# Twelve early score tiles instead of nine, row maxima kept in PSUM, the last two blocks' output factors kept on chip, and no filler products behind the last expert but one

## The chip, the cores and the metric

The kernel runs on one core of a Trainium2 chip. The metric is the device time of one execution in microseconds (us). TensorE (PE in the profile) has a clock that the chip grants at one of two levels, 1.2 or 2.4 GHz; the profile shows the granted share (0.50 or 1.00).

## What is computed

Attention over 4 batches and 8 heads of pooled queries, then a layer of 8 experts over all tokens, then a second layer of experts that works on 32 slots:

```python
q_pool = q.reshape(B, H, S // 2, 2, D).mean(axis=3)          # B 4, H 8, S 1152, D 64
scores = scale * q_pool @ k^T ; scores -= max over keys ; attn = softmax ; x = attn @ v
x = 2304 x 512 tokens
...
out += P[:, e] * (relu(x @ w1[e]) @ w2[e])                   # 8 experts, 512 -> 1024 -> 512
...
logits = x @ phi                                             # 32 slots, 4 for each expert
slot_input = softmax_over_tokens(logits).T @ x
slot_out[e] = relu(slot_input[e] @ s_w1[e]) @ s_w2[e]
c = softmax_over_slots(logits) ; out = c @ slot_out
```

## The kernel before

Everything is written by hand for the five engines, each with its own instruction stream and semaphores; the order of work on each engine is the order in which the code is written.

**Attention** (`attention`) goes through the 32 heads in 16 pairs. For each pair the queries and keys are turned on PE ("turn"), and split into a high and a low half (`q_hi`, `q_lo`, `k_hi`, `k_lo`: ACT copies, DVE subtracts). Then two kinds of products run side by side. The **natural scores** ("nat", PE line L305) have queries on the partitions; they serve only to find each query's maximum. A pair has 5 tiles of queries times 3 chunks of keys, 15 nats, each read by one DVE reduction (`maxima`, L519). The **turned scores** ("s", L319 and L322) have keys on the partitions; ACT takes their exponential into `pt` (L435), GpSimd (POOL) adds these up in `acc` (L585, L588), and PE multiplies them with the values (`times_v`, L331). A pair has two halves of 9 turned scores. The nats of the next pair are mixed with the turned scores of this one (`row_phase`): one of each in turn.

When the nats of the first 3 tiles (or of the last 2) are read, DVE makes the negative maxima in three small steps (`columns`): a reduction over the chunks into `neg_max` (L526), a copy of its high part into `neg_col` (L530, CAST), and the low part by subtraction (L532, TENSOR_TENSOR). PE turns `neg_col` (`turn_max`, L276) and adds it to the turned scores. `neg_max`, `neg_part` and `neg_col` lie in SBUF.

PSUM has four places of two banks, `ring0` to `ring3`. The first three are handed out in turn to turns, nats and turned scores; each fourth piece of the mixed phase goes to `ring3`. A piece waits until what stood in its place has been read.

Before the first mixed phase there is an early list, `EARLY`: the four turns of pair 0, the first 9 nats of pair 0 with six turns of expert weights ("w2", L341) in between, and the first turn of pair 1. The queries of pair 0 are summed by DVE (`q_sum`, L547). The first mixed phase then has 10 nats (6 of pair 0, 4 of pair 1) and 9 turned scores, the second 11 nats and 9 turned scores, later ones 9 or 6 nats and 9 turned scores.

**The first expert layer** (`mixtures`, L1119) runs over 9 blocks of 2 token tiles. At the end of each block the softmax over slots of its 256 tokens is made, turned, and kept in `c_near` (`keep_c`, L1527); for all blocks but the last it is then written to DRAM (`c_far`).

**The tail.** 16 loads of 2 MB bring the second layer's weights (`load_expert`, L987 to L993); the last is cut in four. `second_product` (L1277) uses the last 8. Behind the products of experts 2 to 6 stand filler products into a bank that nobody reads (`BUSY_AT`, L1282). Then the factors of blocks 0 to 7 come back from DRAM in one transfer (L1013, started when `half_in` says that the second of those four pieces has landed), and the output is made in 8 rounds: product (L1305), copies of half the columns on ACT (L1422) and half on DVE (L1598), and a DMA to `out` (L1017). `ROUNDS_OF` lists them as (first token tile, count); a round waits for the copies of the round two before it.

## Time and profile before

| | us |
|---|---|
| median of 3 runs (lowest, highest) | 1744.32 (1743.85, 1747.2) |
| the profiled execution's own time | 1744.18 |
| its span, first to last instruction | 1742.4 |

PE is busy for 1706.2 us of the span (98%), DVE for 1023.9 (59%), ACT for 775.1 (44%), POOL for 418.7 (24%); the granted TensorE clock is 0.988 on average. A timeline row gives the start, the duration, the engine, the line, the operation with what it writes and reads, and in brackets how long the engine sat idle before it and what ended that. Several like instructions in a row are merged (x6). A TensorE row's duration reaches to the modelled end of its last matmul, so rows overlap, and the next row's start shows the pace.

### The profile page before, as it was taken

What the parts mean: (1) busy time and instruction counts of PE and PEld (TensorE: products, weight loads), DVE (VectorE), ACT (ScalarE), POOL (GpSimd) and SP (SyncE); (2) the same over time, 40 slices, a digit from 0 to 9 for tenths busy, and PEclk for the clock granted to TensorE, in tenths of its full rate; (3) what the DMA queues carried; (4) which work ended last, traced back from release to release, by engine and by line L of the source; (5) the groups of instructions that cost most, each with busy time, mean ns of one, the idle gap of its engine ahead of it and who ended that gap; (6) DMA issues with size and microseconds to landing.
All of it is one profiled execution on the core that took longest, in us unless ns stands there. A gap on an engine that the chain in (4) does not pass through costs nothing.

```text
span 1742.4 us, 32098 instructions
## 1 busy us (share of the span) xinstructions
PE 1706.2 (98%) x13405; PEld 1311.3 (75%) x13405; DVE 1023.9 (59%) x1294; ACT 775.1 (44%) x1149; POOL 418.7 (24%) x319
## 2 busy tenths in 40 slices
PE   8999999999999999999999999999999999999977
PEld 6888888888866877777777777777777777777435
DVE  6888787878754556555555555555555555555301
ACT  3544444445456444444444444444444444444101
POOL 3788888888820000000000000000000000000000
PEclk9999999999999999999999999999999999999978
DMA  9531322312036444444443444444444444464998
GB/s 300 147 83 42 73 52 52 74 42 56 15 114 211 159 146 145 140 150 138 143 151 129 152 134 147 134 145 140 150 137 144 150 131 151 158 218 157 402 420 352
DMA packets 158527, 260.68 MB, mean 150 GB/s; under 512 B 46688, under 2 KB 66144, under 8 KB 154080
## 3 DMA queue, kind: packets, MB, share of 16 engines
q1 hardware_dynamic: 158384, 258.63, 45.2%
q8 instruction: 107, 1.75, 0.4%
q14 instruction: 36, 0.29, 0.1%
HBM read 252.84 MB, written 11.01 MB: 151 GB/s over the span
## 4 chain that ended last, share of the span: by engine, by line
PE 65%; DMA 3%; DVE 1%; ACT 1%; issue 0%; SPq 0%
PE ring L1119 45%; PE ring L1129 7%; PE ring L1141 4%; PE ring L1176 4%; DMA wring<-in_moe_w_dram 3%; PE ring L1031 1%; PE ring L1042 1%; PE ring L1229 1%; DVE w_lo L1429 1%; ACT w_hi L1323 0%; PE ring L1305 0%; PE ring L1250 0%; DMA xraw<-c_far 0%; PE ring L1152 0%; ACT hring L1330 0%
## 5 line engine op out<-in xcount | busy, mean ns | idle before, releaser
L1119 PE MATMUL ring<-w_hi,x_split 128*128 128x512 f32 x2304 | 790.8, 404 | 2.5 <-DVE w_lo L1429 2.5
L1119 PEld LDWEIGHTS ring<-w_hi,x_split 128*128 128x128 f32 x2304 | 432.8, 188 | 114.8 <-issue 25.5
L1119 PE MATMUL ring<-w_lo,x_split 128*128 128x512 f32 x1152 | 449.9, 391 | 0.0
L1429 DVE TENSOR_TENSOR w_lo<-w_raw,w_hi 128x1024 fp32r<-128x1024 f32 x288 | 356.7, 1239 | 149.8 <-ACT w_hi L1323 149.8
L1471 DVE COPY h_t<-ring 128x512 f32<-128x512 f32 x288 | 199.2, 692 | 238.0 <-PE ring L1129 238.0
L1369 ACT ACTIVATE wring<-ring,pw 128x512 f32<-128x512 f32 x218 | 150.0, 688 | 421.7 <-PE ring L1119 421.7
L588 POOL TENSOR_TENSOR acc<-acc,pt 128x576 f32<-128x576 f32 x210 | 297.4, 1416 | 28.1
L1323 ACT ACTIVATE w_hi<-w_raw 128x1024 fp32r<-128x1024 f32 x288 | 302.6, 1051 | 0.0
L1608 POOL TENSOR_TENSOR x_split<-xraw,x_split 128x512 fp32r<-128x512 f32 (+1 forms) x20 | 23.6, 1185 | 974.6 <-ACT x_split L1315 974.6
L519 DVE TENSOR_REDUCE neg_part<-ring 116x2 f32<-116x768 f32 (+1 forms) x240 | 228.9, 958 | 44.7 <-PE ring L305 25.6
L1119 PEld LDWEIGHTS ring<-w_lo,x_split 128*128 128x128 f32 x1152 | 217.5, 189 | 37.8
L435 ACT ACTIVATE pt<-ring 128x576 f32<-128x576 f32 x288 | 181.6, 655 | 107.3 <-PE ring L322 101.6
L331 PE MATMUL ring<-pt,v_raw 128*64 128x288 f32 x1152 | 153.0, 411 | 0.0
L1129 PE MATMUL ring<-ident,wring 128*128 128x128 f32 x872 | 130.3, 271 | 0.4 <-ACT wring L1369 0.4
L1129 PEld LDWEIGHTS ring<-ident,wring 128*128 128x128 f32 x872 | 108.0, 139 | 28.6 <-issue 0.6
L331 PEld LDWEIGHTS ring<-pt,v_raw 128*64 128x64 f32 x1152 | 80.2, 138 | 56.6 <-issue 3.7
L1369 ACT ACTIVATE hring<-ring,pw 128x512 f32<-128x512 f32 x70 | 48.2, 688 | 131.2 <-PE ring L1119 131.2
L305 PE MATMUL ring<-k_hi,q_hi 64*116 64x384 f32 (+1 forms) x480 | 85.1, 350 | 3.5 <-DVE neg_part L519 3.3
L319 PE MATMUL ring<-q_hi,k_hi 64*128 64x288 f32 x576 | 85.8, 294 | 0.2 <-DVE k_lo L488 0.2
L319 PE MATMUL ring<-q_lo,k_hi 64*128 64x288 f32 x576 | 85.1, 291 | 0.0
L319 PE MATMUL ring<-q_hi,k_lo 64*128 64x288 f32 x576 | 84.9, 291 | 0.0
L322 PE MATMUL ring<-max_row,max_rows_of 64*128 64x288 f32 x576 | 84.8, 290 | 0.0
(206 smaller groups left out, 1700.6 us busy)
## 6 DMA issues: line engine op xcount, KB each, us to landing
w_raw<-in_moe_w_dram SPq DMA_DIRECT2D x288, 512.0 KB, 3.5
wring<-in_moe_w_dram SPq DMA_DIRECT2D x18, 1024.0 KB, 7.6
wring<-in_moe_w_dram SPq DMA_DIRECT2D x6, 2048.0 KB, 11.7
xraw<-in_moe_w_dram SPq DMA_DIRECT2D x6, 2048.0 KB, 16.6
q_raw<-in_q_dram SPq DMA_DIRECT2D x32, 288.0 KB, 5.6
v_raw<-in_v_dram SPq DMA_DIRECT2D x16, 576.0 KB, 4.8
k_raw<-in_k_dram SPq DMA_DIRECT2D x30, 288.0 KB, 7.4
hring<-in_moe_w_dram SPq DMA_DIRECT2D x3, 2048.0 KB, 20.2
```

Source lines behind the costliest of these rows:

```text
L305: last = pe.matmul(to[0:TQ[t], side, 0:SC], a[p % KQ][rows, Q0[t]:Q0[t] + TQ[t]], b[p % KQ][rows, c * SC:(c + 1) * SC], start=(m == 0), st ...
L319: pe.matmul(to[:, side, 0:SH], a[p % KQ][rows, keys], b[p % KQ][rows, qs], start=(m == 0), stop=False)
L331: last = pe.matmul(pv[D * side:D * (side + 1), 0:SH], v_raw[p % 2][:, side, j, :], pt[g % PTS][:, side, :], start=(j == 0), stop=(j == KT ...
L435: act.activation(pt[g % PTS][:, :, :], buffer("s", p, s)[:, :, 0:SH], ACT.Exp).then_inc(exp_done, 1)
L519: dve.tensor_reduce(neg_part[p % 2][0:TQ[t], t, :, c], buffer("nat", p, n)[0:TQ[t], :, 0:SC], AX.X, ALU.max, negate=True).then_inc(max_don ...
L588: pool.tensor_tensor(acc[n % 2][:, :, :], acc[n % 2][:, :, :], pt[g % PTS][:, :, :], ALU.add).then_inc(added, 1)
L1119: last = pe.matmul(h_ps[n % 3][:, :], a[:, k, toks], w[:, k, :], start=(k == 0 and m == 0), stop=(k == DK - 1 and m == 2))
L1129: last = pe.transpose(t_ps[n % 2][:, j * P:(j + 1) * P], h_slot(n)[:, j * P:(j + 1) * P], ident[:, :])
L1323: act.activation(w1_hi[v % 2][:, 2 * c:2 * c + 2, :], w1_raw[:, 2 * (p % RAWS):2 * (p % RAWS) + 2, :], ACT.Copy).then_inc(w_high, 1)
L1369: act.activation(h_slot(n), h_ps[n % 3][:, :], ACT.Relu, scale=pw[:, t, u // HALVES:u // HALVES + 1]).then_inc(h_kept, 1)
L1429: dve.tensor_tensor(w1_lo[v % 2][:, 2 * c:2 * c + 2, :], w1_raw[:, 2 * (p % RAWS):2 * (p % RAWS) + 2, :], w1_hi[v % 2][:, 2 * c:2 * c + 2, ...
L1471: dve.tensor_copy(h_t[:, v % TURNED, :, i * P:(i + 1) * P], t_ps[n % 2][:, :].rearrange("p (j n) -> p j n", j=FB)).then_inc(t_kept, 1)
```

## The change

- **Early list.** `EARLY` has 12 nats (`EARLY_NATS` = 12): after the 9 of tiles 0 to 2 come the 3 of tile 3. The first mixed phase so has 7 nats (3 of pair 0, 4 of pair 1) in place of 10. The six w2 turns stand one by one behind nats 3, 4, 5, 7, 8 and 9.
- **Row maxima.** `neg_max` is no tile of its own: it lies behind the scores in the PSUM place of the last nat of its group (nat 8 or nat 14). That place is only given on once the third step of `columns` is done. `col_made` is gone; `max_done` counts this third step in place of the reduction of that nat.
- **First queries.** The sum of pair 0's queries, its turn, `q_hi` and `q_lo` are made in two halves, each with a semaphore of its own.
- **Output factors.** `c_near` has two buffers; the factors of blocks 7 and 8 stay in them. One write to `c_far` fewer, and the transfer back carries 1792 columns in place of 2048. `ROUNDS_OF` begins with tiles 16, 17 and the pair (14, 2), all of which need nothing from DRAM.
- **Filler.** `BUSY_AT` ends at expert 5 (`range(2, E - 2)`).

```diff
-    EARLY_NATS = CHUNKS * FIRST_TILES
+    EARLY_NATS = CHUNKS * (FIRST_TILES + 1)
...
-    EARLY_ORDER = [CHUNKS * t + c for c in range(CHUNKS) for t in range(FIRST_TILES)]
-    W2_BEHIND = {2: [0], 4: [1], 6: [2], 8: [3, 4, 5]}
+    EARLY_ORDER = [CHUNKS * t + c for c in range(CHUNKS) for t in range(FIRST_TILES)] + list(range(CHUNKS * FIRST_TILES, EARLY_NATS))
+    W2_BEHIND = {3: [0], 4: [1], 5: [2], 7: [3], 8: [4], 9: [5]}
...
-        neg_max = sb("neg_max", [P, TILES, 2])
...
+        def columns_done(p, i):
+
+            return NAT_NUMBER[p, CHUNKS * TURN_TILES[i][1] - 1] + 1
...
-                    pe.wait_ge(pooled, p + 1)
+                    if p == 0:
+                        pe.wait_ge(pooled_half, 1)
+                    else:
+                        pe.wait_ge(pooled, p + 1)
                     for b in range(QJ):
+                        if p == 0 and b == QJ // 2:
+                            last.then_inc(turned_half, 1)
+                            pe.wait_ge(pooled, 1)
...
-                pe.wait_ge(col_made, 2 * p + i + 1)
                 t0, t1 = TURN_TILES[i]
+                pe.wait_ge(max_done, columns_done(p, i))
...
             def columns(p, i):
 
+
                 t0, t1 = TURN_TILES[i]
-                n = 2 * p + i
-                dve.wait_ge(max_done, NAT_NUMBER[p, CHUNKS * t1 - 1] + 1)
-                dve.tensor_reduce(neg_max[:, t0:t1, :], neg_part[p % 2][:, t0:t1, :, :], AX.X, ALU.min).then_inc(neg_step, 1)
-                dve.wait_ge(neg_step, 2 * n + 1)
+                n, last = 2 * p + i, CHUNKS * t1 - 1
+                neg_max = buffer("nat", p, last)[:, 0, SC:SC + 2 * (t1 - t0)].rearrange("p (t a) -> p t a", a=2)
+                dve.wait_ge(max_done, columns_done(p, i) - 1)
+                dve.wait_ge(neg_step, 3 * n + 1)
+                dve.tensor_reduce(neg_max, neg_part[p % 2][:, t0:t1, :, :], AX.X, ALU.min).then_inc(neg_step, 1)
+                dve.wait_ge(neg_step, 3 * n + 2)
                 if p >= 1:
                     dve.wait_ge(max_turned, n - 1)
-                dve.tensor_copy(neg_col[:, t0:t1, :, 0], neg_max[:, t0:t1, :]).then_inc(neg_step, 1)
-                dve.wait_ge(neg_step, 2 * n + 2)
-                dve.tensor_tensor(neg_col[:, t0:t1, :, 1], neg_max[:, t0:t1, :], neg_col[:, t0:t1, :, 0].bitcast(F32), ALU.subtract).then_inc(col_made, 1)
+                dve.tensor_copy(neg_col[:, t0:t1, :, 0], neg_max).then_inc(neg_step, 1)
+                dve.wait_ge(neg_step, 3 * n + 3)
+                dve.tensor_tensor(neg_col[:, t0:t1, :, 1], neg_max, neg_col[:, t0:t1, :, 0].bitcast(F32), ALU.subtract).then_inc(max_done, 1)
...
-        ROUNDS_OF = [(16, 1), (17, 1), (0, 2), (2, 2), (4, 2), (6, 2), (8, 4), (12, 4)]
+        ROUNDS_OF = [(16, 1), (17, 1), (14, 2), (0, 2), (2, 2), (4, 2), (6, 4), (10, 4)]
...
-            C_OUT_AT = [PIECES * UNITS * (b + 1) + 16 for b in range(NB - 1)]
+            C_OUT_AT = [PIECES * UNITS * (b + 1) + 16 for b in range(NB - 2)]
...
-            BUSY_AT, BUSY_N = [(e, n) for e in range(2, E - 1) for n in range(2)], 3 * P
+            BUSY_AT, BUSY_N = [(e, n) for e in range(2, E - 2) for n in range(2)], 3 * P
...
-        c_far = nc.dram_tensor("c_far", (P, TT * P - 2 * P), F32).ap()
+        c_far = nc.dram_tensor("c_far", (P, TT * P - 4 * P), F32).ap()
```

On DVE, the start of attention before (`q_sum` to the second group of reductions; x9 are nine nats read):

```order
L547 TENSOR_TENSOR q_sum<-q_raw 96x2x6x64
L485 SCALAR_TENSOR_TENSOR q_lo<-ring,q_hi 128x576
L483 TENSOR_TENSOR k_lo<-ring,k_hi 128x384 x3
L519 TENSOR_REDUCE neg_part<-ring 116x2 x9
L526 TENSOR_REDUCE neg_max<-neg_part 128x6
L530 CAST neg_col<-neg_max 128x6
L532 TENSOR_TENSOR neg_col<-neg_max,neg_col 128x6
L488 TENSOR_TENSOR k_lo<-ring,k_hi 128x1024
L491 SCALAR_TENSOR_TENSOR q_lo<-ring,q_hi 128x576
L493 TENSOR_TENSOR k_lo<-ring,k_hi 128x128
L519 TENSOR_REDUCE neg_part<-ring 116x2 x3
```

and in the changed kernel:

```order
L572 TENSOR_TENSOR q_sum<-q_raw 96x2x3x64 x2
L496 SCALAR_TENSOR_TENSOR q_lo<-ring,q_hi 128x288
L502 SCALAR_TENSOR_TENSOR q_lo<-ring,q_hi 128x288
L500 TENSOR_TENSOR k_lo<-ring,k_hi 128x384 x3
L535 TENSOR_REDUCE neg_part<-ring 116x2 x9
L549 TENSOR_REDUCE ring<-neg_part 128x6
L553 CAST neg_col<-ring 128x6
L555 TENSOR_TENSOR neg_col<-ring,neg_col 128x6
L535 TENSOR_REDUCE neg_part<-ring 116x2 x3
L504 TENSOR_TENSOR k_lo<-ring,k_hi 128x1024
L507 SCALAR_TENSOR_TENSOR q_lo<-ring,q_hi 128x576
```

The sum and `q_lo` are in halves, three more reductions stand ahead of the split of pair 1's keys, and the three steps of `columns` write and read a PSUM place.

On PE, from the end of the early list into the first mixed phase, before (the x12 are the last w2 turns, `neg_col` is `turn_max`, 128x96 the turn of pair 1's queries):

```order
L341 MATMUL ring<-ident,wring 128x128 x12
L276 MATMUL ring<-ident,neg_col 128x116 x3
L258 MATMUL ring<-ident,k_raw 128x128 x8
L319 MATMUL ring<-q_hi,k_hi 128x288 x2
L319 MATMUL ring<-q_lo,k_hi 128x288 x2
L319 MATMUL ring<-q_hi,k_lo 128x288 x2
L322 MATMUL ring<-max_row,max_rows_of 128x288 x2
L262 MATMUL ring<-ident,q_sum 128x96 x6
L264 MATMUL ring<-ident,k_raw 128x128
L305 MATMUL ring<-k_hi,q_hi 116x384 x2
L305 MATMUL ring<-k_hi,q_lo 116x384 x2
```

and in the changed kernel, from the twelfth early nat on:

```order
L316 MATMUL ring<-k_hi,q_hi 116x384 x2
L316 MATMUL ring<-k_hi,q_lo 116x384 x2
L316 MATMUL ring<-k_lo,q_hi 116x384 x2
L287 MATMUL ring<-ident,neg_col 128x116 x3
L263 MATMUL ring<-ident,k_raw 128x128 x8
L330 MATMUL ring<-q_hi,k_hi 128x288 x2
L330 MATMUL ring<-q_lo,k_hi 128x288 x2
L330 MATMUL ring<-q_hi,k_lo 128x288 x2
L333 MATMUL ring<-max_row,max_rows_of 128x288 x2
L273 MATMUL ring<-ident,q_sum 128x96 x6
L275 MATMUL ring<-ident,k_raw 128x128
L316 MATMUL ring<-k_hi,q_hi 112x384 x2
```

The last w2 turns are spread between nats, the nat ahead of `turn_max` is the twelfth, and the first nat of the mixed phase is one of tile 4 (112 rows).

On PE, the end of the second layer's weights, before (384 columns are the filler, the last row is all eight output rounds):

```order
L1277 MATMUL ring<-hring,wring 32x128 x16
L1282 MATMUL ring<-hring,wring 32x384 x8
L1277 MATMUL ring<-hring,wring 32x128 x16
L1282 MATMUL ring<-hring,wring 32x384 x8
L1277 MATMUL ring<-wring 32x128 x32
L1305 MATMUL ring<-hring,xraw 128x128 x72
```

and in the changed kernel:

```order
L1305 MATMUL ring<-xraw,wring 32x128 x16
L1310 MATMUL ring<-xraw,wring 32x384 x8
L1305 MATMUL ring<-hring,wring 32x128 x32
L1305 MATMUL ring<-wring 32x128 x32
L1333 MATMUL ring<-hring,xraw 128x128 x72
```

The two groups of filler behind expert 6 are gone; experts 6 and 7 follow each other.

## Rows read from the trace of the kernel before

**Rows 1.** Busy time by stretch: from, to, length, busy time (instructions), clock, DMA.

```profile
0.00:60.00 60.00, 52.28 (x491) 42.13 (x493) 42.15 (x56) 23.62 (x39) 27.59 (x28) 0.97 1.00 293
60.00:1608.00 1548.00, 1544.12 (x11617) 1208.44 (x11612) 957.01 (x1176) 735.86 (x1082) 388.32 (x289) 1.00 0.39 123
1608.00:1640.00 32.00, 29.26 (x182) 17.90 (x185) 13.40 (x27) 7.92 (x16) 0.96 (x1) 0.89 0.99 392
1640.00:1721.00 81.00, 68.86 (x888) 33.03 (x884) 5.42 (x29) 2.48 (x4) 1.81 (x1) 0.87 1.00 419
```

**Rows 2.** Timeline of DVE, the first 24 us.

```profile
5.41 0.95 DVE L547 TENSOR_TENSOR q_sum<-q_raw 96x768 f32<-96x768 f32 x1 [3.80 <-DMA q_raw<-in_q_dram]
7.93 0.76 DVE L485 SCALAR_TENSOR_TENSOR q_lo<-ring,q_hi 128x576 fp32r<-128x576 f32 x1 [1.57 <-ACT q_hi L414]
10.33 7.87 DVE L519 TENSOR_REDUCE neg_part<-ring 116x2 f32<-116x768 f32 x9
18.65 0.17 DVE L532 TENSOR_TENSOR neg_col<-neg_max,neg_col 128x6 fp32r<-128x6 f32 x1
21.91 1.22 DVE L488 TENSOR_TENSOR k_lo<-ring,k_hi 128x1024 fp32r<-128x1024 f32 x1 [3.10 <-ACT k_hi L416]
```

**Rows 3.** Timeline of DVE, a read of 288 columns from PSUM.

```profile
57.64 0.46 DVE L500 TENSOR_SCALAR inv<-ring 128x288 f32<-128x288 f32 x1 [0.85 <-PE ring L290]
```

**Rows 4.** Timelines of DVE and POOL around two of the `columns`.

```profile
30.32 0.61 DVE L530 CAST neg_col<-neg_max 128x4 fp32r<-128x4 f32 x1
30.97 1.74 DVE L532 TENSOR_TENSOR neg_col<-neg_max,neg_col 128x4 fp32r<-128x4 f32 x1
30.86 1.82 POOL L576 TENSOR_TENSOR q_sum<-q_raw 96x768 f32<-96x768 f32 x1
49.03 1.32 DVE L532 TENSOR_TENSOR neg_col<-neg_max,neg_col 128x6 fp32r<-128x6 f32 x1
```

**Rows 5.** Line L1484: duration ns min/median/max, start of first and last.

```profile
L1484 DVE COPY phi_sb<-ring x9: 225/226/228, 678.7 to 1628.6; 128x64 f32<-128x64 f32 x9
```

**Rows 6.** Timeline of PE, first and second mixed phase.

```profile
34.50 0.43 PE L305 MATMUL ring<-k_hi,q_hi 64*116 64x384 f32 x2 [2.25 <-DVE neg_part L519]
...
43.73 0.34 PE L305 MATMUL ring<-k_hi,q_hi 64*116 64x384 f32 x2
...
44.80 0.34 PE L305 MATMUL ring<-k_hi,q_hi 64*116 64x384 f32 x2
...
51.27 0.43 PE L305 MATMUL ring<-k_hi,q_hi 64*116 64x384 f32 x2 [1.07 <-DVE neg_part L519]
```

**Rows 7.** Busy time by stretch, behind PE's first long wait.

```profile
35.90:39.30 3.40, 3.40 (x16) 1.91 (x16) 1.61 (x2) 1.15 (x2) 2.65 (x2) 0.50 1.03 396
```

**Rows 8.** Timelines of DVE and PE, end of a later mixed phase.

```profile
84.61 0.17 DVE L532 TENSOR_TENSOR neg_col<-neg_max,neg_col 128x4 fp32r<-128x4 f32 x1
85.01 0.52 PE L276 MATMUL ring<-ident,neg_col 116*128 116x116 f32 x3
```

**Rows 9.** Timeline of PE, last filler and last expert.

```profile
1721.34 1.47 PE L1282 MATMUL ring<-hring,wring 128*32 128x384 f32 x16
1722.62 1.93 PE L1277 MATMUL ring<-wring 128*32 128x128 f32 x64
```

**Rows 10.** Issues of line L993, and what its transfers took.

```profile
L993 SPq DMA_DIRECT2D wring<-in_moe_w_dram x2: 432/434/435, 1705.2 to 1705.7; - x2
...
DMA to landing us min/median/max: 17.9/18.0/18.0
```

**Rows 11.** Timelines of PE and of SP's queue, the output.

```profile
1727.36 1.22 PE L1305 MATMUL ring<-hring,xraw 32*128 32x128 f32 x32 [1.68 <-DMA xraw<-c_far]
...
1728.96 0.33 SPq L1017 DMA_DIRECT2D out_dram<-wring  x1
...
1736.62 0.33 SPq L1017 DMA_DIRECT2D out_dram<-wring  x1
```

**Rows 12.** Busy time by stretch, the output.

```profile
1728.00:1730.00 2.00, 1.57 (x37) 1.41 (x35) 1.29 (x2) 1.08 (x2) 0.00 (x0) 0.72 0.24 93
1730.00:1736.00 6.00, 5.22 (x87) 4.66 (x80) 3.29 (x4) 2.90 (x4) 0.00 (x0) 0.52 0.94 371
```

More of the change, by code:

```diff
@@ L413, in split @@
                 elif p == 0:
-                    act.activation(q_hi[0][:, :].rearrange("p (a n) -> p a n", a=2), frm[:, :, 0:SH], ACT.Copy, scale=SCALE).then_inc(high, 1)
+                    act.activation(q_hi[0][:, SH:SQ], frm[:, 1, 0:SH], ACT.Copy, scale=SCALE).then_inc(high, 1)
                 elif i == 0:
@@ L909, in mixtures @@
         assert C_LOAD % len(WIDE) == 2
-        c_full = behind_c(0).rearrange("p k n -> p (k n)")
+        c_full = behind_c(0).rearrange("p k n -> p (k n)")[:, 0:P * T0[NB - 2]]
         def factors(r):
             first, count = ROUNDS_OF[r]
-            return c_near[:, P * first - T0[NB - 1] * P:P * (first + count) - T0[NB - 1] * P] if first >= T0[NB - 1] else c_full[:, tokens(r)]
+            if first < T0[NB - 2]:
+                return c_full[:, tokens(r)]
+            b = max(b for b in range(NB) if T0[b] <= first)
+            return c_near[b % 2][:, P * (first - T0[b]):P * (first - T0[b] + count)]
         def round_columns(r, half):
```

39 lines of the change are left out of this document (26 added, 13 removed).

## The prediction

> **What bounds the kernel now.** I read the busy times by stretch first [rows 1]. From 60 to 1608 us PE is busy for 1544.12 of 1548.00 us at full clock. DVE is busy for 957 there, and DMA works at a share of 0.39. Whatever the change takes off DVE in that stretch buys nothing. From 1608 us to 1721 us it is the other way round: DMA's share is 0.99 and 1.00, and the weights decide. They are asked for as PE frees places, so this stretch starts earlier if everything before it does, but does not become shorter. So there are two places where time can be had: the first 60 us, in which PE is busy for 52.28, and what follows the last weights.
>
> Then the timelines of the first 60 us. Up to about 24 us DVE sets the pace: it reads the nine early nats without a pause, 7.87 us or 0.875 each, and then stands idle for 3.10 us until pair 1's keys are there [rows 2]. In the mixed phases PE sets the pace: a nat and a turned score begin every 44.80 - 43.73 = 1.07 us, 0.53 for a piece, and DVE follows. Twice it does not: PE waits 2.25 us at 34.50 and 1.07 us at 51.27 for a maximum [rows 6]. Just ahead of both, the three small steps of `columns` were slow: the copy took 0.61 and the subtraction 1.74 us at 30.97, 1.32 us at 49.03, where they take 0.17 when POOL is quiet [rows 2, 4]. The one at 30.97 ends at 32.71; POOL's sum, begun at 30.86, ends at 32.68. DVE had waited for it. After the first wait PE's clock is at 0.50 for 3.4 us of full work [rows 7].
>
> **The three steps in PSUM.** They now have one operand in PSUM and at most one in SBUF. The nearest operation with one input from PSUM and one from SBUF is the split of keys at 21.91, 1.22 us for 1024 columns, beside `q_lo` at 7.93, 0.76 for 576 [rows 2]: the time goes with the columns and leaves no room for a wait on POOL. A copy of 64 columns from PSUM takes 225 to 228 ns in all nine cases [rows 5], so a step on 4 or 6 columns should take 0.17 or 0.18. I take 0.17 to 0.23 for each. The Trainium skill ("SBUF — State Buffer", "Who interferes with whom") has DVE instructions with two SBUF inputs, and copies in a two-port mode, contend with GpSimd, and those with at most one SBUF input outside such a mode not; the sum below is what this gives. The skill also has a table against the change ("VectorE: DVE Perf Modes", the section on the TRN2 errata): a PSUM source costs a fixed 120 cycles against 58, at 0.96 GHz an estimated 0.065 us more for each step. By it the sum would be 0.2 to 0.3 us smaller; the rows [rows 2, 5] show no such difference.
>
> What the chains cost before: at the first of PE's two waits 0.61 + 1.74 against 0.34, 2.0 us; at the second 1.32 against 0.17, 1.15 us. These are nearly PE's 2.25 and 1.07. New is that the place of nat 8 or 14 stays taken through the three steps, some 0.6 us longer. In the first two mixed phases its next user comes four pieces later, 2.1 us after the nat began. The nat takes 0.5 us and its reduction 0.95, DVE's start lies some 0.2 behind, the steps take 0.6: 2.25 to 2.3. I charge 0.15 us in the first phase and 0.2 in the second. In the later phases nobody wants that place before `turn_max`, and there the third step ended at 84.61 + 0.17 = 84.78, PE came at 85.01 [rows 8]. The steps will end 0.2 us earlier, so a wait needs 0.45 us of misjudgement. Charged at nothing.
>
> **Three more early nats.** They fall into DVE's idle 3.10 us [rows 2]: three readings at 0.875 are 2.6 us, then the keys are there. PE makes them between DVE's readings, where it waits for places anyway. So the first mixed phase starts when it did, and is three pieces shorter: 3 x 0.53 = 1.6 us. This is exact as long as 2.6 fits under 3.10.
>
> **PE's first wait.** With three nats fewer ahead and the steps short, DVE is at most 0.2 us behind when PE makes the four nats of pair 1. The 2.25 us go, less 0.15 for the place held: 2.1. Bounds 1.8 and 2.5 (the nat behind the wait runs slowly too, 0.43 for its first pair against 0.34).
>
> **The clock behind it.** 3.4 us at half clock did what 1.7 us do at full [rows 7]: 1.7 us. The drop came behind 2.25 us without any work. No such gap is left at that place. Bounds 0 (it falls somewhere else in the first 60 us, see the rivals) and 1.7.
>
> **PE's second wait.** 1.07 us, less the 0.2 us for the place held, plus some 0.15 of slow restart: 1.0. Bounds 0.8 and 1.3.
>
> **The first queries in halves.** Sum, turn, `q_hi` and `q_lo` follow each other, from 5.41 to 7.93 + 0.76 = 8.69 us, 3.3 us. The halves overlap. DVE's `q_lo` ends on a half: a read of 288 columns takes 0.46 against 0.76 [rows 2, 3], 0.3 gained; ACT's copy gains some 0.2 in the same way and PE, which turns the first half while the second is summed, some 0.25; two instructions for one on DVE cost 0.1. In all 0.65 to 0.8 us. The third piece of keys and the first reading at 10.33 stand behind `q_lo`, because PE waits for its place, and move with it. I take 0.7, bounds 0.2 (the keys' own transfers, or a fixed cost for each half of 0.15) and 0.9.
>
> Sum for the start: 1.6 + 2.1 + 1.7 + 1.0 + 0.7 = 7.1 us. The upper bounds add up to 8.0, the lower to 4.4. I choose a little above the middles, since a wait costs more than the idle time shows (the first pair behind each takes 0.43 for 0.34 [rows 6], and the pieces behind it start slowly): **7.5 us**.
>
> **One transfer to `c_far` fewer, two buffers.** One issue of SP's queue in the stretch where PE is the bound, with 0.39 of DMA used [rows 1]: nothing. The `x_low` waits of `keep_c` are for blocks long split: nothing.
>
> **The filler behind expert 6.** Two groups of 16; the second lasts 1722.62 - 1721.34 = 1.28 us [rows 9], both 2.56. PE could be that much earlier. But the weights decide: the last two pieces are issued by 1705.7 and take 17.9 and 18.0 us [rows 10], so the last lands at 1723.6. Behind it is an eighth of the expert's products (1.93 / 8 = 0.24) and the end of the last, 0.5 us in all: 1724.1 where the products ended at 1722.62 + 1.93 = 1724.55. That is 0.45 us, bounds 0.2 and 0.5. It counts only through the output.
>
> **The output.** PE waits 1.68 us for the factors at 1727.36 [rows 11], with two rounds done. DMA's share is 0.24 from 1728 to 1730, 93 GB/s, then 0.94 [rows 12]: the third round's transfer is issued at 1728.96 and moves from about 1730. From there 16 token tiles, 4.19 MB, leave at some 400 GB/s (371 in [rows 12], 419 in [rows 1]) in 10.5 us, up to 1740.5; the last transfer is issued at 1736.62 [rows 11], when DMA still has work: DMA bounds the output. Now the third round is (14, 2) and needs no transfer: it starts where PE now falls idle, 1727.36 - 1.68 = 1725.68, less the 0.45 from above, plus 0.25 for the copies of round one: 1725.5. From its first product to its issue the third round took 1728.96 - 1727.36 = 1.6 us [rows 11]: issue near 1727.1, and the stream starts 1.8 us earlier. Round (0, 2) needs the factors, whose 1 MB is an eighth smaller (0.3 us at 419 GB/s [rows 1]), at 1727.05: issue 1728.65, when the third round's 0.5 MB (1.3 us) are nearly gone; a gap of 0.2 us. The rounds of 4 tiles come one place earlier and are ready before they are needed. The stream ends 1.8 - 0.2 = **1.6 us** earlier. Bounds: 0.4 (the stream starts when the factors land, as now) and 2.1.
>
> The sum is 7.5 + 1.6 = 9.1 us, on the profiled execution's own 1744.18 us: **1735.1 us**. The median of the runs before is 1744.32, 0.14 us above it, so no shift between the two is needed.
>
> **The rivals.**
> - *The clock falls elsewhere in the start.* Before turn (1, 1) PE now waits for the twelfth reading with only `turn_max`, eight transposes and one turned score behind it; it may lose full clock there. For it: the three last readings take 2.6 us, and PE has some 2 us of work meanwhile. Against it: the drop in the rows came behind 2.25 us of nothing. Price 1.7 us: 1736.8.
> - *The clock falls in the tail because the filler is gone.* PE will stand idle for a part of the 2.56 us of filler ahead of the last expert. The products and output rounds then run at half pace: the third round is issued 1 us later: 1736.1. The Trainium skill says why filler was there ("TensorE: Matmul & The Clock Gate", "What's actually happening"): activity releases the throttle. No row shows that stretch without filler.
> - *Slower: the held place stops PE.* If the three steps still wait for POOL (1.74 and 0.61 us) they end up to 1.9 us later, and PE, which needs the place of nat 14 at `turn_max`, waits 1.9 - 0.45 = 1.45 us in each of some 15 pairs: 22 us, with the gains in the first two waits gone as well, 1744.2 - 4 + 22 = 1762. It decides from 0.45 us of extra time on, and turns the sign at 0.45 + 9.1 / 15 = 1.05 us. Against it: the splits read PSUM and SBUF beside a busy POOL without delay.
> - *The start's gain is met by a transfer.* DMA's share is 1.00 in the first 60 us [rows 1], and pair 3's inputs come last. If they land after PE wants them, up to 4 us go: 1739.
>
> **How the numbers follow.** The forecast 62%, the clock at the start 15%, in the tail 11%, a transfer 5%, the held place 4%, something else 3%. The bounds of the forecast's own sum are 4.4 + 0.4 = 4.8 and 8.0 + 2.1 = 10.1 (1739.4 and 1734.1); with all terms at one end unlikely, and a little more room below for the count of pieces, the range is 1732.8 to 1739.6. What a measurement of this kernel can tell from no change is 0.2%, 3.5 us: all cases but the held place, and half of the rest, are faster than 1740.8. Faster 94%, same 3%, slower 3%.
>
> **What would show it.** In the profile after: L555's durations all near 0.17 to 0.2 (the highest was 1.74); PE's waits of 2.25 and 1.07 us gone; the clock at 1.00 from 30 to 45 us; the first reading of a nat near 9.6 instead of 10.33; the phases behind at the same length as before, only earlier by 7 to 8 us; DMA's share high from about 1728.3 minus that shift. The prediction is wrong if PE's waits reappear at the end of each pair, if the clock is 0.50 somewhere in the first 30 us, or if the last output transfer is issued no earlier relative to the last weights.

## The result, and the profile after

The changed kernel takes 1738.44 us, median of 7 runs (1736.64 to 1739.89); the kernel before, beside it, 1744.32 (1742.49 to 1747.2, 7 runs). The ratio is 0.9965, 95% interval 0.9954 to 0.9976: faster by 5.9 us. In a later comparison the same kernel took 1738.24 against 1744.97, ratio 0.9966. The forecast was 1735.1 us: direction and range hold, but a third of the gain is missing.

The profiled execution took 1736.64 us, the fastest of the seven, with a span of 1734.8. It is 7.5 us shorter than the one before, 1.6 us more than the medians differ; a reading of it alone would credit the change with too much. The busy times by stretch, columns as in [rows 1], with the two edges in between shifted by the gain:

```profile
0.00:60.00 60.00, 56.70 (x543) 45.36 (x545) 42.85 (x63) 25.39 (x44) 28.68 (x30) 1.00 1.00 287
60.00:1604.00 1544.00, 1540.18 (x11566) 1205.20 (x11563) 929.25 (x1172) 733.47 (x1079) 386.37 (x288) 1.00 0.39 124
1604.00:1636.00 32.00, 29.26 (x192) 18.07 (x191) 13.82 (x28) 7.78 (x16) 1.11 (x2) 0.95 1.00 401
```

PE is busy for 56.70 of the first 60 us where it was busy for 52.28, and its clock is full there (it was 0.97). From 60 us on PE has the same work in the same time; DVE is busy for 28 us less, and as forecast that buys nothing there. Next the steps of `columns`, the copy (L553) and the subtraction (L555): number, duration ns minimum, median and maximum.

```profile
L553 DVE CAST neg_col<-ring x32: 165/166/169, 19.2 to 471.1; 128x6 fp32r<-128x6 f32 x16, 128x4 fp32r<-128x4 f32 x16
```

```profile
L555 DVE TENSOR_TENSOR neg_col<-ring,neg_col x32: 166/166/171, 19.4 to 471.3; 128x6 fp32r<-128x6 f32 x16, 128x4 fp32r<-128x4 f32 x16
```

All 64 take 0.17 us; the 1.74, 1.32 and 0.61 of [rows 4] are gone, and so are PE's waits of 2.25 and 1.07 us [rows 6] (the longest left in the mixed phases is 0.19) and the stretch at half clock [rows 7]. The first mixed phase now takes PE from 23.71 to 33.29 us, and the four readings of pair 1 follow the steps without a pause (timeline of DVE):

```profile
28.51 0.17 DVE L549 TENSOR_REDUCE ring<-neg_part 128x4 f32<-128x12 f32 x1
28.72 0.17 DVE L553 CAST neg_col<-ring 128x4 fp32r<-128x4 f32 x1
28.92 0.17 DVE L555 TENSOR_TENSOR neg_col<-ring,neg_col 128x4 fp32r<-128x4 f32 x1
29.00 4.04 DVE L535 TENSOR_REDUCE neg_part<-ring 116x2 f32<-116x768 f32 x4
```

What did not come as forecast stands ahead of that. The timeline of DVE, the first 24 us, to be read against [rows 2]:

```profile
7.38 0.46 DVE L502 SCALAR_TENSOR_TENSOR q_lo<-ring,q_hi 128x288 fp32r<-128x288 f32 x1
...
9.47 3.54 DVE L535 TENSOR_REDUCE neg_part<-ring 116x2 f32<-116x768 f32 x4
13.49 0.96 DVE L535 TENSOR_REDUCE neg_part<-ring 116x2 f32<-116x768 f32 x1 [0.48 <-PE ring L316]
14.78 0.96 DVE L535 TENSOR_REDUCE neg_part<-ring 116x2 f32<-116x768 f32 x1 [0.34 <-PE ring L316]
16.08 2.78 DVE L535 TENSOR_REDUCE neg_part<-ring 116x2 f32<-116x768 f32 x3 [0.34 <-PE ring L316]
...
19.47 2.85 DVE L535 TENSOR_REDUCE neg_part<-ring 116x2 f32<-116x768 f32 x3
23.39 1.22 DVE L504 TENSOR_TENSOR k_lo<-ring,k_hi 128x1024 fp32r<-128x1024 f32 x1 [1.08 <-ACT k_hi L430]
```

The first reading begins at 9.47 instead of 10.33 us: the halves gave what they should. But DVE, which read nine nats without a pause before, now waits for PE again and again, and the keys' split starts at 23.39, 1.48 us later than before. PE's own timeline of that stretch:

```profile
12.08 0.66 PE L352 MATMUL ring<-ident,wring 128*128 128x128 f32 x4 [0.73 <-DMA wring<-in_moe_w_dram]
12.67 0.43 PE L316 MATMUL ring<-k_hi,q_hi 64*116 64x384 f32 x2
...
13.38 0.66 PE L352 MATMUL ring<-ident,wring 128*128 128x128 f32 x4
13.96 0.43 PE L316 MATMUL ring<-k_hi,q_hi 64*116 64x384 f32 x2
...
20.91 0.52 PE L287 MATMUL ring<-ident,neg_col 116*128 116x116 f32 x3
21.26 1.04 PE L263 MATMUL ring<-ident,k_raw 128*128 128x128 f32 x8
...
22.95 0.71 PE L273 MATMUL ring<-ident,q_sum 96*128 96x96 f32 x6
```

One nat and one turn of w2 (L352) take PE 13.96 - 12.67 = 1.29 us, against DVE's 0.875 for a reading: PE has become the bound of the early list. (In a second trace of this kernel, below, PE does not wait for its weights, DVE waits once, for 0.35 us, and the list still takes 11.53 us from the first nat to `turn_max`, where it took 10.13 before.) `turn_max` starts at 20.91, where it started at 19.43, and what follows it up to the first mixed nat is 2.80 us of PE's own work, as it was before.

At the end, the timeline of PE (L1305 the last two experts, the last one from 1714.95 us on, L1333 output) and the transfers of the last weights, to be read against [rows 9 to 11]:

```profile
1712.47 1.95 PE L1305 MATMUL ring<-hring,wring 128*32 128x128 f32 x64 [0.37 <-DMA hring<-in_moe_w_dram]
1714.95 1.08 PE L1305 MATMUL ring<-wring 128*32 128x128 f32 x32 [0.53 <-DMA wring<-in_moe_w_dram]
1716.23 1.09 PE L1305 MATMUL ring<-wring 128*32 128x128 f32 x24 [0.20 <-DMA wring<-in_moe_w_dram]
1717.51 0.42 PE L1305 MATMUL ring<-wring 128*32 128x128 f32 x8 [0.19 <-DMA wring<-in_moe_w_dram]
1718.34 0.73 PE L1333 MATMUL ring<-hring,xraw 32*128 32x128 f32 x16 [0.40 <-ACT hring L1447]
1719.48 0.75 PE L1333 MATMUL ring<-hring,xraw 32*128 32x128 f32 x16 [0.41 <-DVE wring L1626]
1720.83 1.22 PE L1333 MATMUL ring<-hring,xraw 32*128 32x128 f32 x32 [0.60 <-DMA xraw<-c_far]
```

```profile
L1021 SPq DMA_DIRECT2D wring<-in_moe_w_dram x2: 432/938/1443, 1698.0 to 1698.5; - x2
...
DMA to landing us min/median/max: 18.9/18.9/19.0
```

The last expert's products now follow their weights piece by piece, where they ran through in one row of 64 before [rows 9]; PE's 1.68 us for the factors are 0.60, with three rounds done instead of two.

### The profile page after: what moved, and what is told of

Same layout as the page of the kernel before. It is cut to its first block, busy times and chain, and to the rows that moved or that the text cites. A ratio compares the mean times of both kernels' runs of the same rounds, so it can differ in the third digit from the quotient of the medians.

```text
span 1734.8 us, 32068 instructions
## 1 busy us (share of the span) xinstructions
PE 1701.8 (98%) x13373; PEld 1311.1 (76%) x13373; DVE 996.7 (57%) x1296; ACT 774.4 (45%) x1150; POOL 417.8 (24%) x319
## 4 chain that ended last, share of the span: by engine, by line
PE 65%; DMA 2%; DVE 1%; ACT 1%; issue 0%; SPq 0%
PE ring L1147 45%; PE ring L1157 7%; PE ring L1169 4%; PE ring L1204 4%; PE ring L1059 1%; DMA wring<-in_moe_w_dram 1%; DMA xraw<-in_moe_w_dram 1%; PE ring L1070 1%; PE ring L1257 1%; DVE w_lo L1457 1%; PE ring L1278 0%; PE ring L1305 0%; ACT w_hi L1351 0%; PE ring L1333 0%; DMA xraw<-c_far 0%
## 5 line engine op out<-in xcount | busy, mean ns | idle before, releaser
L613 POOL TENSOR_TENSOR acc<-acc,pt 128x576 f32<-128x576 f32 x210 | 297.3, 1416 | 28.1
## 6 DMA issues: line engine op xcount, KB each, us to landing
xraw<-in_moe_w_dram SPq DMA_DIRECT2D x6, 2048.0 KB, 16.9
```

What stands on the lines that cost most here:

```text
L613: pool.tensor_tensor(acc[n % 2][:, :, :], acc[n % 2][:, :, :], pt[g % PTS][:, :, :], ALU.add).then_inc(added, 1)
```

## The experiments

The changed kernel unless said otherwise. Times are medians; the ratio is to the kernel before, run beside each. One median is good to about 1 us, the ratios to 0.001, 1.7 us, so that terms below 2 us are read from the traces.

**Both mechanisms of the start, each undone alone.** Nine early nats:

```diff
-    EARLY_NATS = CHUNKS * (FIRST_TILES + 1)
+    EARLY_NATS = CHUNKS * FIRST_TILES
...
-    W2_BEHIND = {3: [0], 4: [1], 5: [2], 7: [3], 8: [4], 9: [5]}
+    W2_BEHIND = {2: [0], 4: [1], 6: [2], 8: [3, 4, 5]}
```

> The changed kernel with nine early nats and the six turns of w2 at their old places; all else as changed. Two theories on the gain that is missing at the start. (A) The twelve early nats gave almost nothing: in the trace of the changed kernel the list from the first nat to the end of turn_max takes 12.4 us and the first mixed phase starts at 23.7 us instead of 22.2, so that the 1.6 us that three pieces fewer save are eaten up there. Then undoing the twelve costs 0 to 0.5 us: 1738.4 to 1739.0. (B) The twelve gave their 1.6 us, and the late first mixed phase of that one execution comes from transfers that happened to land 1.4 to 2.1 us later: then this kernel is 1.6 us slower, 1740.0, and its first mixed phase starts as late as with twelve. The start of the first mixed phase decides: 21.5 to 22.3 us by A, 23 to 24 by B.

1739.56 us (10 runs), ratio 0.9978, interval 0.9968 to 0.9987. The time lies between the two theories. The first mixed phase starts at 23.04, as (B) has it, but not for its reason alone: in this execution PE waited 1.31 us for the first w2 unit, which landed at 11.65, and 0.34 for the sum of pair 1's queries. From the first nat to `turn_max` it took 11.56 us, 10.25 without the wait for w2, and 10.13 in the kernel before. PE's waits in the mixed phases stay away with nine nats too. What the twelve save behind the list is exactly the three pieces: from the first mixed nat to the first nat of the second phase 16.87 us here, 15.32 with twelve, 1.55 less.

The maxima in SBUF again:

```diff
+        neg_max_sb = sb("neg_max", [P, TILES, 2])
...
-                neg_max = buffer("nat", p, last)[:, 0, SC:SC + 2 * (t1 - t0)].rearrange("p (t a) -> p t a", a=2)
+                neg_max = neg_max_sb[:, t0:t1, :]
```

> The changed kernel with the negative maxima in an SBUF tile again, all else (the place of the last nat that stays taken too) as changed. If the place of the maxima is what took the slow steps away, the copy of 4 or 6 columns takes 0.6 to 1.7 us again where POOL works, PE waits 2 us in the first and 1 us in the second mixed phase, and the clock falls behind the first wait: 1738.4 + 2.1 + 1.7 + 1.0 = 1743.2. This is also the test of the rival by which the held place stops PE: the steps now wait for POOL and the place of nat 14 is held meanwhile, so up to 1.45 us may be lost in each of some 15 later pairs: up to 1762. The other theory, by which the two waits went because of the fewer nats ahead of them and not because of PSUM, expects 1738.4 to 1739.

1738.82 us (6 runs), ratio 0.9970, interval 0.9958 to 0.9982: no difference that the times can tell, and nothing of the 1762. The slow steps are back all the same (the page of line L554, the copy, and L556, the subtraction):

```profile
L554 DVE CAST neg_col<-neg_max x32: 173/420/1421, 18.8 to 472.3; 128x6 fp32r<-128x6 f32 x16, 128x4 fp32r<-128x4 f32 x16
```

```profile
L556 DVE TENSOR_TENSOR neg_col<-neg_max,neg_col x32: 167/170/1337, 19.0 to 472.6; 128x6 fp32r<-128x6 f32 x16, 128x4 fp32r<-128x4 f32 x16
```

In the first mixed phase PE loses 0.52 us instead of 2.25, because the steps, at 28.1 to 29.1 us, now lie ahead of POOL's long sum, which starts at 31.94. In the second it waits longer than before, 1.43 instead of 1.07 us: there the held place shows. In thirteen later pairs the subtraction takes 1.33 us again, each time in the place of nat 8, which nobody wants until much later; in the place of nat 14 the copy takes 0.31 us, 0.14 too many, below the 0.45 that the prediction found free. So beyond this second wait the rival of the held place has no price: from the third phase on no wait of PE over 0.2 us is left in attention.

Both edits together:

> The changed kernel with both undone: nine early nats and the negative maxima in SBUF. Undone alone, the nine cost 1.1 us (1739.56) and SBUF 0.4 us (1738.82), and neither brought back PE's wait of 2.25 us or the lower clock behind it. If the prediction's sum were right (each edit removes its own wait), both together would cost as much as the two alone: 1738.4 + 1.5 = 1739.9. The theory now: the slow subtraction needs POOL's sum to start beside it, and either edit alone pulls the two apart, so the 2.1 us and the 1.7 us of clock are won by either and come back only when both are undone: 1738.4 + 1.6 (three pieces) + 3.8 + 1.0 - 0.7 (the list is shorter) = 1744.1 at most, 1742 to 1743 with the halves and the end still in, and in the trace a subtraction of about 1.7 us, a wait of some 2 us and a clock of 0.50 behind it.

1742.37 us (11 runs), ratio 0.9992, interval 0.9983 to 1.0000. By the ratios that is 4.5 us slower than changed (0.9966), where the two edits alone cost 2.1 and 0.7; each is good to 1.7 us, so the times alone don't show that the prices do not add. Timelines of DVE, POOL and PE:

```profile
30.08 0.51 DVE L554 CAST neg_col<-neg_max 128x4 fp32r<-128x4 f32 x1
30.62 1.72 DVE L556 TENSOR_TENSOR neg_col<-neg_max,neg_col 128x4 fp32r<-128x4 f32 x1
```

```profile
30.53 1.79 POOL L602 TENSOR_TENSOR q_sum<-q_raw 96x768 f32<-96x768 f32 x1
```

```profile
32.40 0.43 PE L317 MATMUL ring<-k_hi,q_hi 64*116 64x384 f32 x2 [2.05 <-DVE neg_col L556]
```

The subtraction starts 0.09 us behind POOL's sum and ends with it, and PE waits 2.05 us. Either edit alone takes most of this wait away: with PSUM 0.16 us is left, since the step no longer waits for POOL, and with the twelve 0.52, since they move it out of POOL's sum. The lengths of the two stretches, from the first mixed nat to the second phase's first nat and from there to the third phase's, with the clock (nine and SBUF, then nine and PSUM):

```profile
21.91:40.70 18.79, 16.44 (x172) 12.87 (x172) 14.70 (x17) 7.53 (x13) 13.08 (x9) 1.00 0.91 263
40.70:59.65 18.95, 17.35 (x190) 14.09 (x189) 16.67 (x21) 7.70 (x14) 12.13 (x9) 1.00 1.03 343
```

```profile
23.04:39.91 16.87, 16.47 (x171) 12.80 (x170) 12.42 (x17) 7.42 (x12) 13.09 (x9) 1.00 0.92 239
39.91:57.39 17.48, 17.31 (x190) 14.08 (x188) 14.59 (x21) 7.55 (x13) 12.13 (x9) 1.00 1.02 376
```

With twelve they are 15.68 and 18.95 in SBUF, 15.32 and 17.49 in PSUM. So the place of the maxima is worth 3.4 us in these stretches with nine nats and 1.8 with twelve; 1.5 of either lie in the second stretch, where only PSUM takes PE's wait away. From the first nat to the third phase, less PE's waits for the first w2 unit, it takes 50.7 us with nine and SBUF, 48.9 with twelve and SBUF, 47.8 with nine and PSUM, and 47.1 to 47.4 in four traces with twelve and PSUM: the twelve nats are worth 1.8 us beside SBUF and 0.5 beside PSUM. One row goes against the forecast's account of the clock: it is 1.00 behind these 2.05 us without work, where it fell behind 2.25 us in [rows 7] and behind 2.29 us in the next experiment.

**The end alone**, on the kernel before (two buffers `c_near`, the order of rounds, no filler behind expert 6):

```diff
-        ROUNDS_OF = [(16, 1), (17, 1), (0, 2), (2, 2), (4, 2), (6, 2), (8, 4), (12, 4)]
+        ROUNDS_OF = [(16, 1), (17, 1), (14, 2), (0, 2), (2, 2), (4, 2), (6, 4), (10, 4)]
...
-            BUSY_AT, BUSY_N = [(e, n) for e in range(2, E - 1) for n in range(2)], 3 * P
+            BUSY_AT, BUSY_N = [(e, n) for e in range(2, E - 2) for n in range(2)], 3 * P
```

> The kernel before with the change's end alone: two buffers for the output factors, (14, 2) as third round, no unread products behind expert 6. By the prediction's term 1.6 us: 1742.7. If the end gave more, as the single profiled execution suggests (it gained 3.2 us from 1620 us on, beside a transfer-bound stretch that was 1.65 us shorter): 1741.1. If the clock that falls in the tail eats it up: 1744.3 or more.

1742.73 us (11 runs) against 1743.7, ratio 0.9993, interval 0.9984 to 1.0001. The forecast's 1.6 us lie in the interval, and so does nothing. From the last expert's last product to the end of the span the trace has 16.51 us; the kernel before has 17.84, with a stretch at half clock in it (below).

**PSUM alone beside that.** The kernel before with the end's changes and the negative maxima in PSUM, so that against the last one only their place differs.

```diff
-        neg_max = sb("neg_max", [P, TILES, 2])
...
+                neg_max = buffer("nat", p, last)[:, 0, SC:SC + 2 * (t1 - t0)].rearrange("p (t a) -> p t a", a=2)
```

> The kernel before with the end's changes and the negative maxima in PSUM: no halves, nine early nats. Against e3_end_alone (1742.7) only the place of the maxima differs. The prediction's terms for it are 2.1 + 1.0 and, for the clock, 1.7 us: 1737.9 if the clock does not fall. In the traces so far (nine early nats, with halves) the first two mixed phases are 1.92 and 1.26 us shorter with PSUM than with SBUF: 3.1 us, 1739.6. The rival, by which the gain of the two waits is met by something later, expects less than 1.5 us of gain: 1741.2 or more.

1739.54 us (12 runs), ratio 0.9974, interval 0.9966 to 0.9983: 3.2 us less than with the end alone, 3.3 by the ratios. In the traces the two stretches take 16.87 and 17.48 us here, 20.24 and 18.38 there, 4.3 us less in all. This execution loses some of it ahead of them: its first nat came 0.8 us later, since keys landed late (a wait of 1.79 us ahead of L256), and the clock was at 0.50 from 9.3 to 12.7 us. With nine nats this is the largest single part of the change.

**The halves undone** (`q_sum`, turn, `q_hi` and `q_lo` of pair 0 in one piece):

```diff
-                    if p == 0:
-                        pe.wait_ge(pooled_half, 1)
-                    else:
-                        pe.wait_ge(pooled, p + 1)
+                    pe.wait_ge(pooled, p + 1)
...
-            for half, done in enumerate((pooled_half, pooled)):
-                js = slice(QJ // 2 * half, QJ // 2 * (half + 1))
-                dve.tensor_tensor(q_sum[0][:, js, :, :].rearrange("p j a d -> p a j d"), q_raw[0][:, :, js, 0:D], q_raw[0][:, :, js, D:2 * D], ALU.add).then_inc(done, 1)
+            dve.tensor_tensor(q_sum[0][:, :, :, :].rearrange("p j a d -> p a j d"), q_raw[0][:, :, :, 0:D], q_raw[0][:, :, :, D:2 * D], ALU.add).then_inc(pooled, 1)
```

> The changed kernel with the first pair's queries summed, turned and split whole again (halves undone), all else as changed. The prediction's term is 0.7 us; the first nat of the changed kernel begins at 8.49 to 9.02 us in six traces, against 9.30 and 9.68 of the two kernels without halves, about 0.8 us. Expected: first nat near 9.5 and 0.7 us slower than the changed kernel beside it, 1739.2. Rival: the early list waits for the first w2 unit (landed at 10.8 to 12.3 us) in any case, so that only 0 to 0.3 us come through.

1740.58 us (12 runs), ratio 0.9977, interval 0.9969 to 0.9986, beside 1738.24 and 0.9966 for the changed kernel. The first nat starts at 9.76 instead of 9.13 us and the third phase at 57.05 instead of 56.25: 0.6 to 0.8 us, the forecast's term. The medians say 2.3, the ratios 1.9; the pair of nine nats with the halves (1739.56, ratio 0.9978) and without them (1739.54, ratio 0.9974, the last experiment) says nothing at all. Both lie within the noise of the term that the traces show.

**The early list.** The turns of w2 in three pairs:

```diff
-    W2_BEHIND = {3: [0], 4: [1], 5: [2], 7: [3], 8: [4], 9: [5]}
+    W2_BEHIND = {5: [0, 1], 7: [2, 3], 9: [4, 5]}
```

> The changed kernel with the same twelve early nats, but the six turns of w2 in three pairs behind the readings 5, 7 and 9 instead of one by one behind 3, 4, 5, 7, 8, 9. By theory A, PE bounds the early list, with about 0.3 us lost at each change between a nat and a turn of w2: three changes there and back fewer, and no wait for the first w2 unit at 11.4 us (0.72 us). The list gets 1.0 to 1.7 us shorter, the first mixed phase starts at 22.2 to 22.9 us, and the time is 1737.0 to 1737.4. By theory B (late transfers of pair 1's inputs hold the first mixed phase) nothing moves: 1738.4.

1738.15 us (5 runs), ratio 0.9967, interval 0.9954 to 0.9979: no difference. The list itself is 11.33 us long, from the first nat to `turn_max`, instead of 12.42. But 0.73 of these 12.42 were the wait for w2; the changed kernel's second trace has 11.53 without it, so that pairs save 0.2 us, where three changes at 0.25 would be 0.75. DVE reads eight nats without a pause here, and PE's nats start 0.87 us apart from 10.74 to 12.47, at DVE's pace: early in the list DVE holds PE again. And the first mixed phase starts at 23.70, not a step earlier; timelines of POOL and PE:

```profile
21.01 1.82 POOL L601 TENSOR_TENSOR q_sum<-q_raw 96x768 f32<-96x768 f32 x1 [18.80 <-DMA q_raw<-in_q_dram]
```

```profile
22.97 0.69 PE L273 MATMUL ring<-ident,q_sum 96*128 96x96 f32 x6 [0.91 <-POOL q_sum L601]
```

The next bound lies behind that: pair 1's queries landed at 20.88, POOL sums them for 1.82 us, and PE waits 0.91 us. The same kernel with these queries loaded ahead of the keys:

```diff
             early_w2(sp)
+            load_q(1)
             load_k(1)
-            load_q(1)
```

> The changed kernel with the turns of w2 in three pairs (as in e6) and pair 1's queries loaded ahead of pair 1's keys. In e6 the early list ended at 19.95 us, 1 us earlier than changed, and yet the first mixed phase began at 23.70: PE waited 0.88 us for POOL's sum, which began at 21.01, as soon as the queries had landed (20.88). If this landing is what holds the first mixed phase, the sum now starts at about 19.0 (behind the last step of columns), the first mixed phase at 22.0 to 22.8 us, and the time is 1736.6 to 1737.4. If the keys, now behind the queries, land later than PE wants them (about 20.5), or if the start is given back later, 1738.1 as e6.

1738.61 us (6 runs), ratio 0.9969, interval 0.9957 to 0.9981. The queries land at 16.63, POOL's sum starts at 19.43 behind `columns`, the wait is gone, and the first mixed phase starts at 23.06 us, where 22.0 to 22.8 were expected. The third starts at 55.85 us, the earliest of all traces and 0.4 us ahead of the changed kernel's second trace. That is less than the medians can tell.

The same with the turns in threes:

```diff
-    W2_BEHIND = {5: [0, 1], 7: [2, 3], 9: [4, 5]}
+    W2_BEHIND = {6: [0, 1, 2], 9: [3, 4, 5]}
```

> The changed kernel with pair 1's queries ahead of its keys and the turns of w2 in two groups of three, behind the readings 6 and 9: two changes between nats and w2 turns instead of six, at 0.23 us each. If PE is what bounds the early list, first nat to turn_max take 12.4 - 0.9 = 11.5 us less the 0.72 us of waiting for w2, 10.8 to 11.3, and the first mixed phase starts at 22.3 to 22.8 us: 0.8 to 1.3 us faster than the changed kernel. If not, no change.

1738.18 us (11 runs), ratio 0.9968, interval 0.9958 to 0.9978; list 12.28 us, first mixed nat at 23.72: the expectation (10.8 to 11.3, and 22.3 to 22.8) fell. With fewer changes still, PE first runs into DVE (seven nats without a turn between them) and then keeps it waiting, 1.02 us behind the seventh reading (timeline of DVE):

```profile
9.65 6.13 DVE L535 TENSOR_REDUCE neg_part<-ring 116x2 f32<-116x768 f32 x7
16.81 1.82 DVE L535 TENSOR_REDUCE neg_part<-ring 116x2 f32<-116x768 f32 x2 [1.02 <-PE ring L316]
```

**The end, one part each.** The unread products behind expert 6 again:

```diff
-            BUSY_AT, BUSY_N = [(e, n) for e in range(2, E - 2) for n in range(2)], 3 * P
+            BUSY_AT, BUSY_N = [(e, n) for e in range(2, E - 1) for n in range(2)], 3 * P
```

> The changed kernel with the unread products behind expert 6 again. By the prediction their removal is worth 0.45 us, through the output only: 1738.9. If the clock that falls in the tail without them costs as much as they did: 1738.4, with the clock full until later in the tail. If it costs more: 1737.5 and faster.

1739.54 us (7 runs), ratio 0.9970, interval 0.9960 to 0.9981: not to be told from the changed kernel by the times. Timeline of PE, and the transfers of the last weights:

```profile
1718.72 1.47 PE L1310 MATMUL ring<-hring,wring 128*32 128x384 f32 x16
1720.01 1.93 PE L1305 MATMUL ring<-wring 128*32 128x128 f32 x64
```

```profile
L1021 SPq DMA_DIRECT2D wring<-in_moe_w_dram x2: 432/432/432, 1703.2 to 1703.7; - x2
...
DMA to landing us min/median/max: 16.7/16.8/16.9
```

The last weights land at 1703.7 + 16.9 = 1720.6 us and the products end at 1721.94, 1.36 us behind. Without the filler they end 0.47 us behind (1717.94 and 1717.47 in the trace of the changed kernel), and so they do in all twelve traces without it. Its removal gives 0.4 us against the kernel before (0.85 behind) and up to 0.9.

The round (14, 2) last:

```diff
-        ROUNDS_OF = [(16, 1), (17, 1), (14, 2), (0, 2), (2, 2), (4, 2), (6, 4), (10, 4)]
+        ROUNDS_OF = [(16, 1), (17, 1), (0, 2), (2, 2), (4, 2), (6, 4), (10, 4), (14, 2)]
```

> The changed kernel with the rounds of the output in another order: (14, 2), whose factors stay on chip, last instead of third. By the prediction the third round without a wait lets the output's stream start earlier, worth about 1.3 us (1.6 less a part of the filler's 0.45): 1739.7. If the end of the output is set by what is stored and loaded alone, and not by when the third round starts: 1738.4. In the trace the first transfer behind the second round's is issued then only after the factors have landed.

1738.68 us (5 runs), ratio 0.9968, interval 0.9955 to 0.9980; the medians can't tell the order's worth. The trace can:

```profile
1718.67 0.73 PE L1333 MATMUL ring<-hring,xraw 32*128 32x128 f32 x16 [0.40 <-ACT hring L1447]
1721.21 1.47 PE L1333 MATMUL ring<-hring,xraw 32*128 32x128 f32 x32 [1.81 <-DMA xraw<-c_far]
```

PE waits 1.81 us for the factors with two rounds done, and from the last product to the end it takes 18.19 us, where the twelve traces with the new order have 16.51 to 17.43, mean 17.04: 1.1 us. The clock is at 0.50 for 3.4 us of these 18.19; the two traces of the new order with just that have 17.23 and 17.43, which makes it 0.9.

**The changed kernel once more.**

> The changed kernel itself once more, beside the other three. 1738.4 again by its first seven runs. In its trace: whether PE's wait for the first w2 unit at 11.4 us and the start of the first mixed phase at 23.7 us belong to the kernel or to that execution (three other kernels with the same start show 23.2 to 24.0), and whether the clock falls once near 510 us, as in five of ten profiled executions of this study, where it costs 1.6 us from the second pair to the last.

1738.24 us (5 runs, 1737.88 to 1738.80), ratio 0.9966, interval 0.9952 to 0.9979. First nat 9.13, `turn_max` 20.66, first mixed nat 23.46, second phase 38.78, third 56.25. There is no wait for the w2 unit here (it landed at 11.77, PE came later), so the 0.73 us belong to the first execution; the rest of the list's length belongs to the kernel.

## Why the prediction was right, and where it was too high

**The failed step** is the one on three more early nats: that they "fall into DVE's idle 3.10 us", that "PE makes them between DVE's readings", and that "the first mixed phase starts when it did". The 3.10 us, from 18.81 to 21.91, are idle on DVE, but PE is at work from 19.43 us on, with `turn_max`, the keys' turn, a turned score and the queries' turn, 2.81 us up to the first mixed nat. The only slack of PE in the list was 0.25 + 0.69 us of waiting ahead of `turn_max`, here in the timeline of the kernel before:

```profile
18.09 0.66 PE L341 MATMUL ring<-ident,wring 128*128 128x128 f32 x4 [0.25 <-ACT wring L451]
19.43 0.52 PE L276 MATMUL ring<-ident,neg_col 116*128 116x116 f32 x3 [0.69 <-ACT wring L451]
...
22.24 0.43 PE L305 MATMUL ring<-k_hi,q_hi 64*116 64x384 f32 x2
```

Three nats at 0.53 are 1.6 us, and the w2 turns, now one by one, add two more changes between the two kinds of work; a nat alone takes 0.53, a turn in a pair 0.51 (13.17 to 14.20 us for two in the trace with pairs), the two together 1.29, so a change there and back costs 0.25. The sum is 1.6 + 0.5 - 0.94 = 1.2 us, and in a trace in which PE never waited for w2 (the maxima in SBUF) the list takes 11.48 us against 10.13 before, 1.35 more. In four traces of the changed start it takes 11.5 to 12.4 us, with up to 0.73 of waiting for w2. So the term of 1.6 us came in the mixed phase and went out ahead of it: the first mixed nat stands at 23.2 to 24.0 us, not at 21.5.

**The rest of the start, term by term**, from the first stretch (20.34 us before, 15.32 after): three pieces 1.55 (forecast 1.6); PE's first wait 1.92 (18.79 less 16.87; forecast 2.1); the clock 20.34 - 18.79 = 1.55 (1.7), with 0.2 of shorter wait in it (2.05 for 2.25). The second stretch went from 18.37 to 17.49 us, 0.88 (1.0). The halves 0.7 (0.7). Together with the list's 1.9 us of loss (12.0 us in the mean of four traces, waits for w2 included, less 10.1), the third phase starts at 56.0 to 56.8 us in four traces, 56.40 in the mean, against 60.95 and 61.23 in the two of the old start: 4.7 us, where 7.5 were forecast. Adding 0.4 us to the sum for "slow restarts" had nothing behind it.

**What was right for another reason.** The first wait and the clock were charged to PSUM and the nats together. The runs show that each alone would have taken most of the first wait: their gains do not add. The second wait only PSUM takes. Undone alone, the twelve cost 0.5 us in the traces and PSUM 1.6, together 2.1; undone together they cost 3.4. The account of the clock is only partly shown: it fell in both traces of the old start and in none of the changed one, but not behind 2.05 us without work, and in one trace (PSUM and end) it fell at 9.3 us in a wait of only 1.79. The length of the idle time alone does not decide it, and what does stays open.

**The end.** Filler 0.38 us (forecast 0.45, and by the mechanism forecast: the weights decide). The third round's transfer is issued 3.58 us behind the landing of the last weights in the changed kernel, 5.25 us before: 1.7 earlier, forecast 1.8. Output 17.84 - 17.04 = 0.8 us, by the order alone 0.9 to 1.1 (forecast 1.6 - 0.45 = 1.15). The trace of before has a half-clock stretch of 6.8 us in its output; against the two of the new order that have one as long (17.25 and 17.39) the gain is 0.5. In all 0.9 to 1.5, forecast 1.6. Start and end give 4.7 + 1.2 = 5.9 us, measured 5.9 and, with the ratio of the second comparison, 0.0034 x 1744 = 5.9. That they meet so closely is luck: the end is open by 0.3 us either way, and each total by 1.7.

**The rivals.** The clock falls elsewhere in the start: in none of the four traces of the changed start. The clock in the tail: not in the trace of after, where it stays at 1.00 from 1692 to 1729.6 us. But in five of the twelve traces of kernels without that filler it falls 2.7 to 3.7 us behind the last expert's products, as here (queries ahead of keys, products ended at 1722.78):

```profile
1725.60:1732.40 6.80, 6.57 (x108) 6.34 (x112) 3.52 (x5) 2.94 (x5) 0.00 (x0) 0.50 0.88 345
```

From the last product to the end the four of them with the new order take 17.23 to 17.43 us, the seven others 16.51 to 17.25, mean 16.90: 0.4 us. It falls with the filler too: in the trace of before it is at 0.50 for 6.8 us from 1728.9 on, 4.3 us behind the last product ([rows 12] cut through this stretch), and in the other trace with filler, its return alone, not until 1734. So no run shows that the missing filler brings the clock down. The held place: its mechanism is real (1.43 for 1.07 us in the second phase with SBUF) but PSUM removes what it needs, and no later phase wants the place that early. A transfer that meets the start's gain: not pair 3's inputs, as thought, but the first w2 unit and pair 1's queries, early in the list.

The Trainium skill ("SBUF — State Buffer", "Who interferes with whom") held: with the same instructions, only the maxima's place differing, the subtraction with two SBUF inputs took up to 1.34 us and with one 0.17. A table of the Trainium skill ("VectorE: DVE Perf Modes", the section on the TRN2 errata) would have each step with a PSUM source longer by an estimated 0.065 us (120 cycles against 58 at 0.96 GHz); measured are 0.166 from PSUM and 0.17 at the shortest from SBUF.

## What to carry to other kernels

Work fits into a gap only if every engine that must do it is idle there: look at the timeline of all its engines over the gap, not only of the one that shows it. Where two edits attack the same wait, price it once; the second is worth only what is left. And place work of another kind in a list that is bound by PE (here the w2 turns) with both engines in view: single turns cost PE 0.25 us each by the rows, pairs made the list 0.2 us shorter, and threes 0.75 longer, since PE first ran into the reader and then kept it waiting.

A wait for a neighbour's instruction depends on when the two meet. Moving apart by a few us what starts side by side can take the wait away as well as removing its cause can, but only the latter holds for every meeting: with twelve nats and SBUF the first wait shrank to 0.52 us and the second grew to 1.43, and in none of the ten traces with the maxima in PSUM did PE wait for these steps for more than 0.2 us.
